# Linear attention before two mixture layers: numerators laid out by query instead of by feature

## The edit

The numerators are turned round. The queries' features become the stationary operand, 64 queries at a time with two such blocks in the two column halves, and the 65 columns of keys-times-values and key sums of a head move past them. The result has queries on the partitions, five groups a head, the denominator as the 65th column of each group. VectorE adds 1e-6 to the 10 denominators of a partition, takes one reciprocal of them, and multiplies. Five transposes on TensorE bring the result back to features by queries, into the banks of the numerators, and one copy on ScalarE takes it to SBUF. The fifth group of a head computes its 64 queries in both column halves. A pair's numerators are all done at the end of its step, and its transposes in the next one; the order on TensorE, ScalarE and VectorE is changed.

```diff
+            VW = DH + 1
+            GROUPS = (SEQ + P - 1) // P
...
-            rden = [sb(f"rden{i}", [P, SEQ // 2]) for i in range(2)]
+            rden = sb("rden", [P, 2, GROUPS])
+            x_tok = sb("x_tok", [P, GROUPS, P])
...
-            ps_num, ps_den = pb("ps_num"), pb("ps_den")
+            ps_num = a.enter_context(nc.psum_tensor("ps_num", [P, 2, 512], F32))
+            num_rows = ps_num[:, :, 0:GROUPS * VW].rearrange("p h (g w) -> p h g w", w=VW)
+            x_turned = ps_num[:, :, :].rearrange("p h w -> p (h w)")
...
-                    def numerators(c):
...
-                        for bank, cols, free in ((ps_den, slice(DH, P), den_done), (ps_num, slice(0, DH), xo_done)):
-                            wait(pe, free, 2 * j + c)
-                            for s in range(2):
-                                for h in range(2):
-                                    at = h * SEQ + c * HS
-                                    ins = nc.tensor.matmul(bank[h * DH:(h + 1) * DH, 0:HS], kvs[jpar][:, 2 * h + s, cols],
-                                                           eq[jpar][:, s, at:at + HS], start=(s == 0), stop=(s == 1))
-                            ins.then_inc(num_done, 1)
+                    def numerators():
...
+                        pe.wait_ge(qexp_done, NC * (m + 1))
+                        pe.wait_ge(kv_copied, m + 1)
+                        wait(pe, xo_done, m)
+                        for h in range(2):
+                            for g in range(GROUPS):
+                                for s in range(2):
+                                    for u in range(2):
+                                        at = h * SEQ + min(g * P + u * DH, SEQ - DH)
+                                        ins = nc.tensor.matmul(num_rows[u * DH:(u + 1) * DH, h, g, :],
+                                                               eq[mpar][:, s, at:at + DH], kvs[mpar][:, 2 * h + s, :],
+                                                               start=(s == 0), stop=(s == 1))
+                        ins.then_inc(num_done, 1)
+                    def transpose_x():
...
+                        pe.wait_ge(x_tok_done, m)
+                        for g in range(GROUPS):
+                            ins = nc.tensor.transpose(x_turned[:, g * P:(g + 1) * P], x_tok[:, g, :], ident[:, :])
+                        ins.then_inc(xT_done, 1)
                     if part != "end":
-                        key_values(0)
+                        transpose_q(0)
                         project(0)
                         project(1)
-                        transpose_q(0)
-                        numerators(1)
                         transpose_q(1)
+                        transpose_x()
+                        key_values(0)
+                        transpose_q(2)
                         key_values(1)
-                        transpose_q(2)
                         project(2)
                     if part != "begin":
-                        numerators(0)
+                        numerators()
...
-                    def denominators(c):
...
-                        nc.scalar.activation(rden[c][:, :], ps_den[:, 0:HS], ACT.Copy, bias=1e-6).then_inc(den_done, 1)
+                    def copy_x():
...
+                        nc.scalar.activation(xo[par_was][:, :], x_turned[:, 0:SEQ], ACT.Copy).then_inc(xo_done, 1)
...
                         exp_k(pair_before, 2)
                         exp_q(0)
-                        denominators(1)
                         between()
                         exp_q(1)
                         exp_k(now, 0)
+                        copy_x()
                         exp_q(2)
                         exp_k(now, 1)
-                    if part != "begin":
-                        denominators(0)
...
-                        nc.vector.tensor_copy(kvs[mpar][:, :, 0:DH], sums[:, :, 0:DH])
-                        nc.vector.tensor_copy(kvs[mpar][:, :, DH:P],
-                                              sums[:, :, DH:DH + 1].to_broadcast([P, 4, DH])).then_inc(kv_copied, 1)
+                        nc.vector.tensor_copy(kvs[mpar].rearrange("p g w -> p (g w)"),
+                                              ps_kv[:, 0:4 * VW]).then_inc(kv_copied, 1)
-                    def normalise(c, between=lambda: None):
...
-                        nc.vector.reciprocal(rden[c][:, :], rden[c][:, :]).then_inc(rden_done, 1)
...
-                        nc.vector.tensor_tensor(xo[jpar][:, c * HS:(c + 1) * HS], ps_num[:, 0:HS],
-                                                rden[c][:, :], ALU.mult).then_inc(xo_done, 1)
+                    def normalise():
...
+                        nc.vector.tensor_scalar(rden[:, :, :], num_rows[:, :, :, DH], 1e-6, None, ALU.add).then_inc(den_done, 1)
+                        dve.wait_ge(den_done, m)
+                        nc.vector.reciprocal(rden[:, :, :], rden[:, :, :]).then_inc(rden_done, 1)
+                        dve.wait_ge(rden_done, m)
+                        wait(dve, xT_done, m - 1)
+                        nc.vector.tensor_tensor(x_tok[:, :, :].rearrange("p g (h d) -> p h g d", d=DH),
+                                                num_rows[:, :, :, 0:DH],
+                                                rden[:, :, :].unsqueeze(3).to_broadcast([P, 2, GROUPS, DH]),
+                                                ALU.mult).then_inc(x_tok_done, 1)
                     if part != "end":
+                        normalise()
                         subtract_max(0)
                         subtract_max(1)
-                        normalise(1, between=copy_kv)
+                        copy_kv()
                         subtract_max(2)
-                    if part != "begin":
-                        normalise(0)
...
                             if first and f == 0:
-                                step(LAST, False, True, True, part="end")
-                            if first and f == 1:
                                 step(BEYOND, False, False, True)
```

More of the change, by code:

```diff
@@ L169, in attention_then_two_moe_layers @@
             eq = [sb(f"eq{i}", [P, 2, QK]) for i in range(2)]
-            kvs = [room[:, 2 * SEQ:2 * SEQ + 4 * P].rearrange("p (g w) -> p g w", w=P),
-                   sb("kvs1", [P, 4, P])]
+            VW = DH + 1
+            GROUPS = (SEQ + P - 1) // P
+            kvs = [room[:, 2 * SEQ:2 * SEQ + 4 * VW].rearrange("p (g w) -> p g w", w=VW),
+                   sb("kvs1", [P, 4, VW])]
             xo = [room[:, i * SEQ:(i + 1) * SEQ] for i in range(2)]
             zeros = sb("zeros", [P, 3])
-            rden = [sb(f"rden{i}", [P, SEQ // 2]) for i in range(2)]
+            rden = sb("rden", [P, 2, GROUPS])
+            x_tok = sb("x_tok", [P, GROUPS, P])
             qk1 = sb("qk1", [P, QK])
@@ L211, in attention_then_two_moe_layers @@
             rden_done = sem("rden_done")
+            x_tok_done = sem("x_tok_done")
+            xT_done = sem("xT_done")
             xo_done = sem("xo_done")
@@ L215, in attention_then_two_moe_layers @@
             NC = TILES // CT
-            HS = SEQ // 2
             SPLIT = SLOTS // 2
@@ L311, in step @@
                         on, par_was = before(pair, 2)
-                        pool.wait_ge(xo_done, 2 * (i - 1))
+                        pool.wait_ge(xo_done, i - 1)
                         pool.dma_start(x_dram[2 * (on & 1) + par_was, :, on >> 1, :],
@@ L369, in key_values @@
                         for s in range(2):
-                            at = (2 * h + s) * P
+                            at = (2 * h + s) * VW
                             for x in range(SPLIT):
-                                for half in (slice(0, P // 2), slice(P // 2, P)):
-                                    ins = nc.tensor.matmul(ps_kv[half, at:at + DH + 1],
+                                for half in (slice(0, DH), slice(DH, P)):
+                                    ins = nc.tensor.matmul(ps_kv[half, at:at + VW],
                                                            kp[mpar][:, (SPLIT - 1) * h + x, s, half],
-                                                           vv[mpar][:, SPLIT * h + x, 0:DH + 1],
+                                                           vv[mpar][:, SPLIT * h + x, 0:VW],
                                                            start=(x == 0), stop=(x == SPLIT - 1))
@@ L378, in key_values @@
                             ins.then_inc(kv_done, 1)
-                    def numerators(c):
-                        if not (mid, last)[c]:
+                    def numerators():
+                        if not mid:
                             return
[L384 to L388, removed]
-                        for bank, cols, free in ((ps_den, slice(DH, P), den_done), (ps_num, slice(0, DH), xo_done)):
-                            wait(pe, free, 2 * j + c)
-                            for s in range(2):
-                                for h in range(2):
```

(58 more changed lines are left out.)

## What the kernel has to compute

```python
def phi(x):                                   # x: b h 576 64, w_phi: 64 x 128
    proj = einsum('bhsd,df->bhsf', x, w_phi)
    proj = proj - max(abs(proj), axis=-1)
    return concatenate([exp(proj), exp(-proj)], axis=-1)
q_p, k_p = phi(q), phi(k)
kv  = einsum('bhsf,bhsd->bhfd', k_p, v)       # 256 x 64 a head
z   = sum(k_p, axis=2)
num = einsum('bhsf,bhfd->bhsd', q_p, kv)
den = einsum('bhsf,bhf->bhs', q_p, z)[..., None] + 1e-06
attn = num / den
x = attn.transpose(0, 2, 1, 3).reshape(4608, 512)
...                                           # two mixture layers on x
```

## Where the time went without the edit

| | |
|---|---|
| the profiled execution's own time | 1718.96 us |
| its span in the profile | 1717.3 us |
| TensorE matmul busy (PE) | 1656.7 us, 96% of the span |
| VectorE busy (DVE) | 1116.0 us, 65% |
| ScalarE busy (ACT) | 726.1 us, 42% |
| the stores of the first and of the last pair's attention result, issued at | 35.25 us and 390.08 us |
| reciprocals of the denominators (L523), 64 of 128x288 | 124.7 us busy, 1948 ns each |

### One profiled run, no edit

One profiled execution on the slowest core, in us unless ns is written; L12 is line 12 of the kernel. 1 busy time (PEld: TensorE's weight loads), 2 busy tenths in 40 slices (PEclk: granted clock), 3 DMA queues, 4 the chain that ended last, 5 costly groups with the idle time before them and its releaser, 6 DMA issues. The chain is left out here.

```text
span 1717.3 us, 33677 instructions
## 1 busy us (share of the span) xinstructions
PE 1656.7 (96%) x11139; PEld 1341.5 (78%) x11140; DVE 1116.0 (65%) x1966; ACT 726.1 (42%) x1680; POOL 456.3 (27%) x580
## 2 busy tenths in 40 slices
PE   7999999999999999999999999999899999999996
PEld 5666666667888888888888888888788888888885
DVE  5888888878777777777787777777523333333332
ACT  5776677664454444444444444433211111111111
POOL 2222222234232323333232323210221212121211
PEclk9999999999999999999999999999899999999999
DMA  4444444435453535353444435342351133116600
GB/s 168 169 149 148 166 168 158 144 125 190 174 190 134 187 135 193 134 187 138 156 172 158 168 136 190 123 135 74 113 196 37 45 140 138 37 44 232 238 30 18
DMA packets 82860, 241.97 MB, mean 141 GB/s; under 512 B 16065, under 2 KB 16450, under 8 KB 77392
## 3 DMA queue, kind: packets, MB, share of 16 engines
q1 hardware_dynamic: 72400, 212.29, 35.0%
q0 software_dynamic: 10368, 28.53, 4.9%
HBM read 144.28 MB, written 98.65 MB: 141 GB/s over the span
## 5 line engine op out<-in xcount | busy, mean ns | idle before, releaser
L933 PE MATMUL ps_y<-weights,g_hi 128*128 128x512 f32 x1152 | 355.4, 390 | 3.6 <-DVE g_lo L1219 3.6
L816 POOL TENSOR_TENSOR e_split<-e_split 128x512 fp32r<-128x512 f32 x128 | 165.0, 1289 | 447.9 <-ACT e_split L1049 447.9
L933 PEld LDWEIGHTS ps_y<-weights,g_hi 128*128 128x128 f32 x1152 | 215.7, 188 | 50.6 <-DVE g_lo L1219 6.1
L1043 ACT ACTIVATE angle<-angle,half_pi 128x512 f32<-128x512 f32 x144 | 104.4, 725 | 300.2 <-DVE angle L1239 300.2
L933 PE MATMUL ps_y<-weights,g_lo 128*128 128x512 f32 x576 | 224.3, 389 | 0.0
L917 PE MATMUL ps_h<-x_hi,weights 128*128 128x512 f32 x640 | 213.1, 394 | 0.2 <-issue 0.2
L1532 PE MATMUL ps_out<-weights,t_hi 128*128 (+1 forms) x624 | 196.6, 396 | 2.0 <-DVE t_lo L1717 2.0
L917 PE MATMUL ps_h<-x_odd,weights 128*128 128x512 f32 x768 | 187.5, 393 | 0.0
L1516 PE MATMUL ps_hid<-weights,r_hi 128*128 (+1 forms) x624 | 172.0, 398 | 1.9 <-DVE r_lo L1688 1.5
L1227 DVE TENSOR_SCALAR turns<-turns 128x512 f32<-128x512 f32 x144 | 73.5, 510 | 141.3 <-ACT turns L1027 137.7
L917 PEld LDWEIGHTS ps_h<-x_odd,weights 128*128 128x128 f32 x768 | 142.3, 188 | 29.2 <-issue 0.2
(11 more groups left out here) (221 smaller groups left out, 3105.9 us busy)
## 6 DMA issues: line engine op xcount, KB each, us to landing
expert_weights_split<-e_split SPq DMA_DIRECT2D x128, 512.0 KB, 2.7
weights<-expert_weights_split SPq DMA_DIRECT2D x40, 1024.0 KB, 6.4
e_split<-in_moe_w SPq DMA_DIRECT2D x128, 256.0 KB, 2.7
vv<-in_v_pad SPq DMA_DIRECT2D x32, 640.0 KB, 3.9
place<-in_qk_t SPq DMA_DIRECT2D x16, 576.0 KB, 4.6
qk<-in_qk_t SPq DMA_DIRECT2D x16, 576.0 KB, 4.4
x_transposed<-room POOLq DMA_DIRECT2D x32, 288.0 KB, 4.3
x_rows<-place SPq DMA_DIRECT2D x9, 1024.0 KB, 5.1
```

The source lines that it names most:

```text
L816: nc.gpsimd.tensor_tensor(e_split[f % 2][:, 1, :], e_split[f % 2][:, 1, :].bitcast(F32), e_split[f % 2][:, 0, :].bitcast(F32), ALU.subtrac ...
L933: ins = nc.tensor.matmul(ps_y[j][:, :], x, wout_s[:, f, s, :], start=(f == 0 and n == 0), stop=(f == FT - 1 and n == 2))
L1043: nc.scalar.activation(angle[f % 2][:, :], angle[f % 2][:, :], ACT.Sin, bias=half_pi[:, 0:1], scale=-1.0).then_inc(cos_done, 1)
```

## Timing with the edit

Run time went down by 3.2%.

The changed kernel takes 1664.55 us (median of four runs, 1662.99 to 1666.07), the kernel before 1719.74 us beside it: a ratio of 0.9679 with a 95% interval of 0.9663 to 0.9696, so 55 us less.

A forecast was written before the change was run, and what follows sets the result against it. TensorE was taken to bound the 32 attention steps. Product work 0.9 us less, plus 0.8 of wait freed, less 0.3 for new waits, made 1.4 us a step, 43 to 45 us in all: 1677 us, range 1664 to 1698.

The forecast's parts named there:

- a gain of 1.4 us in each of 32 attention steps: Attention steps on TensorE: 0.9 less product work plus 0.8 of wait freed, less 0.3 for new waits.
- The wait of 0.80 us for the keys' exponentials: TensorE's only long gap in an attention step, ended by ScalarE; the new order before project(2) should free most of it.
- the new products at 2.54 us: TensorE, each attention step: 80 records at key_values' pace, where 40 records take 1.27 us.
- the five transposes at 0.78 us: TensorE, each attention step: five added transposes cost 0.78 us, from 0.47 us for three.
- both halves of the old numerators at 2.10 us: TensorE, each attention step: the removed halves of numerators and denominators take 2.10 us each, 4.2 us a step.
- the 0.3 us a step that it kept back for new waits: Attention steps: 0.3 us set aside for new waits, as copy_kv now hides only behind project(2).
- The rival: New products' column tiles don't overlap: about 5.1 us instead of 2.54, 1.7 us more a step, 1773 us; chance of slower 0.05.
- the two long reciprocals were off the path: VectorE, each attention step: losing two long reciprocals counts only through waits; VectorE doesn't become the limit.

## Afterwards

### Why the prediction was right, and what it mis-sized

**The direction and the place were right.** The forecast was 1677 us, by a gain of 1.4 us in each of 32 attention steps, with TensorE as the limit. Measured were 1664.55 us: the attention ended 55.5 us earlier, and the rest of the kernel kept its length within 1.5 us. The size was less well met: 1664.55 lies at the very end of the stated range, 1664 to 1698. A step gained 1.88 us instead of 1.4, and two errors partly offset each other: 0.48 us too little in each of 32 steps, some 15 us, against 5 us that the last pairs didn't gain.

**The main cause.** A step of the attention on TensorE fell from 11.38 to 9.50 us. Shorter products account for 1.06 us of it: numerators by feature took 4.09 us, numerators by query take 2.48, and five transposes 0.55. The wait of 0.80 us for the keys' exponentials accounts for the rest, and TensorE is now busy 200.00 of 200.00 us. The two parts need each other: with the new order alone the kernel took 1717.87 us against 1721.84, with the new products in the old order 1703.67, and with both 1664.55. That is 4 and 18 us against 55. In the old order the new products saved their 1.06 us but waited 0.52 us more, at the two places where TensorE needs ScalarE's exponentials. With the old numerators the new order removed the wait of 0.80 us, and others came up in its place: 0.27 to 0.34 us ahead of the numerators, for two copies of keys times values on VectorE where the changed kernel has one, and 0.2 us or more ahead of the second projection, for exponentials that stand behind ScalarE's copy of the denominators. That these two copies are the cause is read from the trace; no run took them away alone.

**The products.** The forecast took the new products at 2.54 us, from the products of keys and values that have the same form; they took 2.48. It took the five transposes at 0.78 us, from 0.47 for three, and they took 0.55: at 0.11 us for each of these five, three would be 0.33, so the 0.47 holds about 0.14 us at the change from and to another form of product, which transposes that stand behind others don't pay again. It took both halves of the old numerators at 2.10 us; one was 1.99.

**The waits.** The step of the forecast that was mis-sized most is the 0.3 us a step that it kept back for new waits, above all for the copy of keys times values that hides only behind the last projection. No such wait came: the new products need one copy instead of two, and it ended 0.32 us before the numerators started. That is 0.3 of the 0.48 us by which the forecast of a step was short; the transposes and the products, less the old half that was put too high, are the other 0.18. On the other side, not every step gained: 32 times 1.88 us would be 60 us, and 55 were measured. The last two stores of the attention, whose pairs drain beside the first mixture layer, stand 11.96 and 14.81 us behind their predecessors, against 11.78 and 12.59 before. Ahead of transposes of these pairs TensorE waited 1.05 and 2.37 us for ScalarE's exponentials of the queries, where the kernel before had one such wait of 1.48 us (first the changed kernel's rows, then the one of the kernel before):

```profile
312.53 0.52 PE L363 MATMUL ps_qT<-ident,pm 128*128 128x128 f32 x3 [1.05 <-ACT eq L446]
...
317.28 0.56 PE L363 MATMUL ps_qT<-ident,pm 128*128 128x128 f32 x3 [2.37 <-ACT eq L446]
```

```profile
374.95 0.52 PE L357 MATMUL ps_qT<-ident,pm 128*128 128x128 f32 x3 [1.48 <-ACT eq L432]
```

Behind the longer wait the granted clock was lower, too: 0.88 from 310 to 320 us and 0.95 from 320 to 330, so the lower level, 1.2 GHz, for a part of each. In the kernel before it was 1.00 from 360 to 390 us. How much of the 5 us each of the two took wasn't tried.

**The rival.** The strongest way to a slower kernel was that the two column halves don't overlap, for 1.7 us more a step and 1773 us. In the changed kernel they do. Where, in a run, the same products were put in an order by halves, 80 records took 4.63 us instead of 2.48 and the kernel 1731.72 us, slower than before. The rival was thus a real one, and the order of the loops is what keeps it off; its price was put too high, as it took the products at 5.1 us and counted the old wait of 0.80 us on top, which the new order leaves out.

**VectorE.** The forecast said that the two long reciprocals were off the path and that their loss counts only through waits. In the kernel before, a short operation in their place changed nothing (0.9997, 0.9987 to 1.0007), and in the new order with the old numerators nothing either (1717.77 against 1717.87 us). Put back into the changed kernel as added work that nobody waits for, two of them cost 0.2 us a step, about 7 us in all, with VectorE then busy 183.50 of 190 us. So the 124.7 us of reciprocals in the kernel before were worth nothing there, and became worth some microseconds only when TensorE's step had shrunk to nearly VectorE's.

### What to carry to other kernels

Where a product has one operand with few columns, count its time with that operand moving and the other stationary, and then order the loops so that neighbouring products stand in different column halves: here that order alone separated 2.48 from 4.63 us a step. Measure a reordering together with the change that makes room for it, since either alone may only move a wait. When products are turned round, count also the copies that the old layout needed: they can be what the engine waits for. Taking away a long line on an engine that has slack is no gain until the limit comes down to that engine.

### What the runs showed of the hardware

Products that stand in different column halves of TensorE ran side by side where the halves alternated in its queue, and hardly at all where one half was issued behind the other: 80 records of 64 stationary by 65 moving fp32 columns took 2.48 us alternating and 4.63 us by halves. Alternating, two records start about 0.007 us apart and the next two 0.053 us behind; by halves, single records stand 0.055 to 0.062 us apart. The Trainium skill, in "TensorEngine Tiling (Array Packing)", section Key Properties, says that different tiles can load weights and multiply in parallel; the alternating order agrees with it, and the other shows that the order of issue decides how much of it is used.

In the changed kernel three transposes of 128 by 128 took 0.48 us where the projections followed, products of 64 by 128 (206.43 to 206.91), and 0.38 us where five more transposes followed (208.45 to 208.83), so the change of form behind them cost about 0.1 us. The same page and section of the Trainium skill says that a change of tiling mode drains TensorE; the trace agrees with a cost of that sort, though it doesn't show the drain itself.

Added work on VectorE came cheaper than its durations: two operations of 1.84 us raised its busy time by 3.1 us a step, not 3.68. In the rows looked at, the next operation starts 0.08 us before the long one ends (205.65, against an end at 205.73).
